# A three-stage kernel on one core: the stores of g and of the x2 rows are issued by SyncE instead of GpSimd

## The diff under test

SyncE now walks through `schedule()` as the compute engines do. At every second tile of g it waits for the pair and issues its store (`keep`); at every "ship" it issues what its own loop issued before (`after_group`). The last output tiles for the gates, the gate inputs 8 to 11, the four loads of w_out and the first four loads of g are bound to places of that order. In the second stage it stores the x2 rows of block t - 2 right ahead of the first load of g of block t, and those of the last two blocks behind all loads of g. GpSimd keeps none of these stores and forms its routing constants as soon as the attention is over.

```diff
--- before.py
+++ after.py
@@ -660,13 +660,10 @@
                 load_values(m)
             for f in range(WIN + 4, WIN + 8):
                 load_out_tile(f)
-            for m in (8, 9):
-                load_gates(m)
-            for f in range(WIN + 8, FT):
-                load_out_tile(f)
-            for m in (10, 11):
-                load_gates(m)
-            for m in range(PAIRS, NB * PAIRS, 2):
+
+            def after_group(t, g):
+
+                m = t * PAIRS + 2 * g
                 later = [u for u in (m + PAIRS, m + PAIRS + 1) if u < NB * PAIRS]
                 for u in later:
                     load_keys(u)
@@ -677,6 +674,12 @@
                     if u + PAIRS < NB * PAIRS:
                         load_gates(u + PAIRS)
 
+            def keep(t, pair):
+                sp.wait_ge(g_ready, t * FT + 2 * pair + 2)
+                sp.dma_start(g_kept[t][:, pair * 2 * BLK:(pair + 1) * 2 * BLK],
+                             g_full[:, 2 * pair % RING:2 * pair % RING + 2, :].rearrange("p a n -> p (a n)"))\
+                    .then_inc(g_stored[pair % PAIR_SLOTS], 16)
+
             def load_out(n):
 
                 if n == 0:
@@ -722,14 +725,40 @@
                     for n in range(4):
                         load_expert(e + 1, n)
 
-            for n in range(4):
-                load_out(n)
-            for i in range(TILES // 2):
+            for what, *a in schedule():
+                if what == "ship" and a[0] > 0:
+                    after_group(*a)
+                elif what == "up":
+                    if a[1] % 2 == 1:
+                        keep(a[0], a[1] // 2)
+                    if a == [0, 2]:
+                        for f in range(WIN + 8, FT - 1):
+                            load_out_tile(f)
+                        for m in range(2 * PAIRS, 3 * PAIRS):
+                            load_gates(m)
+                    if a == [0, 4]:
+                        load_out_tile(FT - 1)
+                elif what == "settle" and a == [ALL_STEPS - 1]:
+                    for n in range(3):
+                        load_out(n)
+                elif what == "split_out":
+                    if a == [6]:
+                        load_out(3)
+                    elif a in ([9], [13]):
+                        for i in (0, 1) if a == [9] else (2, 3):
+                            load_g(i)
+
+            for i in range(4, TILES // 2):
+                t, pair = divmod(i, FT // 2)
+                if pair == 0 and t > 1:
+                    for s in range(ST):
+                        store_rows(sp, t - 2, s)
                 load_g(i)
                 if i in FIRST_LOADS:
                     load_expert(0, FIRST_LOADS.index(i))
-            for s in range(ST):
-                store_rows(sp, NB - 1, s)
+            for t in (NB - 2, NB - 1):
+                for s in range(ST):
+                    store_rows(sp, t, s)
             for s in range(ST):
                 sp.wait_ge(first_rows_in[s], 16)
             expert_turns(sp, turn)
@@ -779,12 +808,6 @@
                 nc.gpsimd.tensor_tensor(lo, raw, hi.bitcast(F32), ALU.subtract).then_inc(w_lo_done, 1)
                 if j % 4 == 3 and g + 2 < WPC:
                     load_weights(g + 2)
-
-            def keep(t, pair):
-                pool.wait_ge(g_ready, t * FT + 2 * pair + 2)
-                pool.dma_start(g_kept[t][:, pair * 2 * BLK:(pair + 1) * 2 * BLK],
-                               g_full[:, 2 * pair % RING:2 * pair % RING + 2, :].rearrange("p a n -> p (a n)"))\
-                    .then_inc(g_stored[pair % PAIR_SLOTS], 16)
 
             def route_constants():
 
@@ -818,11 +841,7 @@
             load_weights(1)
             for j in range(FT):
                 split_weights(j)
-            for what, *a in schedule():
-                if what == "up" and a[1] % 2 == 1:
-                    keep(a[0], a[1] // 2)
-                if what == "up" and a == [NB - 1, 0]:
-                    route_constants()
+            route_constants()
 
             def expert_rest(e, n, q):
                 g = e * 4 + n
@@ -863,9 +882,6 @@
 
                 return perm[:, ST * e + s:ST * e + s + 1]
 
-            for t in range(NB - 1):
-                for s in range(ST):
-                    store_rows(pool, t, s)
             pool.wait_ge(perm_ready, 1)
             for s in range(ST):
                 pool.wait_ge(x2_stored[s], 16 * (NB - 1))
```

## What the kernel has to compute

```python
state = f[:, :, t, :, None] * state + einsum('bhd,bhe->bhde', k[:, :, t], v[:, :, t])   # t = 0 .. 767, f = sigmoid(f_logit)
y[:, :, t] = einsum('bhd,bhde->bhe', q[:, :, t], state)
x = y.transpose(0, 2, 1, 3).reshape(3072, 384)
h = x @ w_in                                  # 384 x 2048
g = maximum(0.01 * h, h)
x2 = g @ w_out                                # 2048 x 384
logits = x2 @ w_gate                          # 384 x 8; (token, expert) pairs in falling order,
                                              # at most 384 tokens an expert
out[tokens of e] = maximum(x2[tokens of e] @ w1[e], 0) @ w2[e]     # 384 x 1024 x 384, for 8 experts
```

## The kernel as it stood

| | before |
|---|---|
| median of 3 runs | 852.96 us (851.31 to 854.39) |
| the profiled execution's own time | 854.27 us |
| its span in the profile | 852.5 us |
| mean granted TensorE clock | 0.985 |
| PE busy (matmul) | 822.7 us, 96% |
| DVE busy | 476.9 us, 56% |
| ACT busy | 358.2 us, 42% |
| POOL busy | 227.4 us, 27% |
| queue of SyncE's DMAs (q1, hardware) | 80.40 MB, 33.6% of 16 engines |
| queue of GpSimd's DMAs (q0, software) | 41.89 MB, 13.8% of 16 engines |

### One profiled run, no edit

How to read it: one execution, slowest core, us unless ns; L and a number is a source line. 1 busy time by engine, 2 the same in 40 slices (tenths; PEclk the granted TensorE clock), 3 DMA queues, 4 the chain that set the end, 5 groups by cost and what they waited for, 6 DMA issues and landing times.

```text
span 852.5 us, 16562 instructions
## 1 busy us (share of the span) xinstructions
PE 822.7 (96%) x6413; PEld 756.2 (89%) x6413; DVE 476.9 (56%) x1148; ACT 358.2 (42%) x742; POOL 227.4 (27%) x221
## 2 busy tenths in 40 slices
PE   6789999999999999999999999999999999999995
PEld 5677888898888889889999898999999999999995
DVE  8576666666766634547888887887712212212220
ACT  5554555555555434432333432333224544444431
POOL 5730111100111111210000000000036778677731
PEclk8889999999999999999999999999999999999998
DMA  8844545555454436643644643443143554545500
GB/s 237 215 146 142 144 146 157 155 168 148 145 144 131 130 116 227 195 161 109 208 128 115 192 121 94 140 140 95 46 158 115 169 185 146 190 140 175 175 28 28
DMA packets 59974, 123.68 MB, mean 145 GB/s; under 512 B 8336, under 2 KB 37392, under 8 KB 59904
## 3 DMA queue, kind: packets, MB, share of 16 engines
q1 hardware_dynamic: 49152, 80.40, 33.6%
q0 software_dynamic: 10368, 41.89, 13.8%
q10 hardware_dynamic: 384, 0.44, 0.2%
HBM read 83.37 MB, written 34.60 MB: 138 GB/s over the span
## 4 chain that ended last, share of the span: by engine, by line
PE 84%; DVE 3%; ACT 1%; DMA 1%; issue 1%; SPq 0%; POOL 0%; ACTq 0%; DVEq 0%
PE ps_h L1518 15%; PE ps_h L1520 13%; PE ps_h L1519 13%; PE ps_heads L1518 4%; PE ps_heads L1520 4%; PE ps_heads L1519 4%; PE ps_gate L1571 3%; PE ps_u L1518 3%; PE ps_heads L1467 3%; PE ps_gate L1518 3%; PE ps_u L1519 3%; PE ps_u L1520 2%; PE ps_gate L1520 2%; PE ps_gate L1519 2%; PE ps_k L1646 2%; PE ps_y L1493 2%
## 5 line engine op out<-in xcount | busy, mean ns | idle before, releaser
L1518 PE MATMUL ps_h<-x_hi,w_hi 128*128 128x384 f32 x576 | 203.7, 354 | 4.3 <-DVE x_lo L1146 3.8
L1520 PE MATMUL ps_h<-x_hi,w_lo 128*128 128x384 f32 x576 | 195.2, 339 | 0.0
L1519 PE MATMUL ps_h<-x_lo,w_hi 128*128 128x384 f32 x576 | 195.2, 339 | 0.0
L982 ACT ACTIVATE g_hi<-qk 128x384 fp32r<-128x384 f32 x128 | 67.1, 525 | 158.6 <-PE ps_h L1520 82.1
L1518 PEld LDWEIGHTS ps_h<-x_hi,w_hi 128*128 128x128 f32 x576 | 108.7, 189 | 28.0 <-issue 21.3
L1151 DVE TENSOR_TENSOR w_raw<-ps_h,w_raw 128x384 f32<-128x384 f32 x128 | 71.2, 557 | 107.2 <-ACT w_raw L952 106.3
L785 POOL DMA_DIRECT2D g_kept<-w_raw x64 | 34.7, 542 | 290.5 <-DVE w_raw L1151 290.4
L952 ACT ACTIVATE w_raw<-ps_h 128x384 f32<-128x384 f32 x128 | 62.6, 490 | 110.3 <-PE ps_h L1520 109.0
L1519 PEld LDWEIGHTS ps_h<-x_lo,w_hi 128*128 128x128 f32 x576 | 108.9, 189 | 0.0
L1520 PEld LDWEIGHTS ps_h<-x_hi,w_lo 128*128 128x128 f32 x576 | 108.7, 189 | 0.0
L831 POOL TENSOR_TENSOR w_lo<-w_raw,w_hi 128x1536 fp32r<-128x1536 f32 x28 | 98.1, 3515 | 38.8 <-ACT w_hi L1028 38.7
(11 more groups left out here) (228 smaller groups left out, 1606.1 us busy)
## 6 DMA issues: line engine op xcount, KB each, us to landing
g_kept<-w_raw POOLq DMA_DIRECT2D x64, 384.0 KB, 3.0
qk<-g_kept SPq DMA_DIRECT2D x64, 384.0 KB, 3.3
w_raw<-w SPq DMA_DIRECT2D x32, 768.0 KB, 4.5
qk<-qkf SPq DMA_DIRECT2D x64, 144.0 KB, 3.8
vals<-v SPq DMA_DIRECT2D x32, 144.0 KB, 2.9
qk<-qkf SPq DMA_DIRECT2D x60, 72.0 KB, 2.5
x_rows<-cum_rel POOLq DMA_DIRECT2D x21, 192.0 KB, 4.2
xT<-y_pair SPq DMA_DIRECT2D x46, 72.0 KB, 3.0
```

What stands on the lines that cost most here:

```text
L982: nc.scalar.activation(g_hi[:, n % GB, :], g_raw[:, slot, n % 2 * BLK:(n % 2 + 1) * BLK], ACT.Copy)\
L1518: nc.tensor.matmul(to, a_hi, b_hi, start=start, stop=False)
L1519: nc.tensor.matmul(to, a_hi, b_lo, start=False, stop=False)
L1520: last = nc.tensor.matmul(to, a_lo, b_hi, start=False, stop=stop)
```

## Expected

The prediction took TensorE to bound the kernel where the change acts, busy for 309.56 of 310 us from 90 to 400 us. With 0 removed and 0 added on its path, it forecast 852.8 us, no change, range 849.5 to 856.0 us.

## Timing with the edit

Change in run time: -0.38%.

The changed kernel took 850.21 us (median of 12 runs, 847.85 to 851.75) against 852.42 us (12 runs, 850.47 to 854.39) of the kernel before. The ratio is 0.9962, with a 95% interval of 0.9951 to 0.9973: faster by about 3.2 us (2.3 to 4.2 us). The two medians themselves lie 2.2 us apart and the two means 2.9 us, so the size of the gain is known to about 1 us. The profiled execution took 850.29 us, its span is 848.6 us.

What follows compares the result with a forecast made beforehand.

Steps and rivals of the forecast that it cites:

- no store is waited for in the steady part: From 90 to 400 us TensorE is busy 309.56 of 310 us; none of its waits leads back to a store.
- SyncE's added waits have slack: Ring of g: place wanted again after some 15 us, landing 3.0 us, SyncE delay at most 5 us; about 7 us left.
- The feared late keys and gates: SyncE held at one wait: last six blocks each 1 to 2 us late, 9 us, 862 us; slower by over 0.3%: 0.17.
- The waits of the opening: 3.8 us for x_lo and 2.0 us in turning w_out end before the first g store; the change doesn't reach them.
- what isn't on TensorE's path can't move the end: Whole kernel: the effect was summed on TensorE's path alone, giving 852.8 us, no change; within 0.3% had chance 0.68.
- 0 removed, 0 added: On TensorE's path: the sum of what the change takes away and adds, giving no change, 852.8 us.
- short gaps between matmuls: TensorE gaps that no wait row names: only way to be faster, a microsecond or two; faster by over 0.3%: 0.15.
- frees nobody by being free: From 90 to 400 us GpSimd is busy only 33.8 of 310 us, so taking 64 + 21 DMA issues off it helps nobody.
- the 0.32 that was given to both together: Whole kernel: chances of 0.15 for faster by over 0.3% and 0.17 for slower by over 0.3%.

## Afterwards

### Why the prediction of no change was wrong

The prediction was 852.8 us, no change. The time of 850.21 us lies in its range of 849.5 to 856.0 us, but the kernel is faster beyond doubt: ratio 0.9962 (0.9951 to 0.9973), about 3.2 us. That the range held is owed to its width and to no term of the sum. The main cause is a DRAIN, an instruction with which GpSimd closes the program behind all compute: it took 5.948 us before and 4.315 us after, so 1.6 us of the gain. With the stores of g on SyncE, it is the 21 stores of x2 rows that make the difference: with them alone put back on GpSimd, the DRAIN took 6.030 us and the kernel 851.22 us, ratio 0.9979 (0.9967 to 0.9991). The rest, about 1.4 us, goes with the 64 stores of g. Of it 0.5 to 0.6 us is a block of y that reaches ScalarE earlier; the remainder has no cause that was shown.

**That no store is waited for in the steady part: right.** TensorE was busy for 309.56 of the 310 us from 90 to 400 us before the change, and for 309.88 us after it. No wait of TensorE for a store was there to be taken away.

**That SyncE's added waits have slack: right.** With all stores left on GpSimd and only the new order of SyncE's loads and ships, the kernel took 852.46 us, ratio 0.9996 (0.9985 to 1.0007). The feared late keys and gates, 9 us, didn't come. The waits of the opening change from one execution to the next: the first profile of the kernel before had none for a tile of w_out, its second had two, of 2.4 and 2.2 us, and the changed kernel's had two, of 2.2 and 2.6 us. All end before the first store of g.

**That what isn't on TensorE's path can't move the end: wrong, and this is the step that failed.** The sum, "0 removed, 0 added", was made on TensorE's path, and the kernel doesn't end there. The last activation began at 842.80 us, the last scatter was landed at about 846 us, and the span ended at 852.5 us. Those last 6 us are one DRAIN of GpSimd, 5.948 us before and 4.315 us after, 1.633 us less. The prediction's one way to be faster, short gaps between matmuls, isn't this either. The DRAIN is in no row of busy time, but the gap between the last row of the timeline and the end of the span was there to be read. That the stores act through the DRAIN is shown by two pairs of kernels that differ only in the 21 stores of x2 rows, issued by GpSimd or by SyncE:

| stores of g on | DRAIN, x2 stores on GpSimd | on SyncE | difference | difference of the ratios, x 852 us |
|---|---|---|---|---|
| SyncE | 6.030 us | 4.315 us | -1.715 us | 0.9962 - 0.9979: -1.4 us |
| GpSimd | 5.948 us | 9.215 us | +3.267 us | 1.0037 - 0.9996: +3.5 us |

The intervals of the ratios leave 1.4 us on the first difference and 1.6 us on the second. The sign turns with the DRAIN, and the time follows each way. With only the x2 stores moved, the kernel became slower than before: 855.59 us, ratio 1.0037 (1.0022 to 1.0053).

**That GpSimd, being idle, "frees nobody by being free": wrong in a small term.** What counted by these traces was not GpSimd's 0.54 us for an issue but the 384 KB of the store beside other transfers. Near 93 us a store of g was in flight with the pieces of y that ScalarE needed, which took 3.1 to 4.6 us to land; in the changed kernel the store stands behind them in one order, they took 2.4 to 3.2 us, and 0.5 to 0.6 us came to TensorE at that place in all four profiled kernels that have the stores of g on SyncE and the tiles where they were (the changed one, the one with the x2 stores put back on GpSimd, and two with 85 DMAs of 1 or 8 KB added on GpSimd). In the kernel before, profiled a second time, in the one with only the new order and in the one with only the x2 stores moved, it is gained by none. The changed kernel and the one with only the x2 stores moved differ in who issues the stores of g and in when GpSimd forms its routing constants; the two with small DMAs form them as late and gain it too, so it is the stores. That the two transfers slow each other while both are in flight is read from these times; no run moved this one store alone.

**What stays open of the second half.** With the stores of x2 rows on GpSimd, moving those of g to SyncE is worth 0.9996 - 0.9979 = 0.0017, or 1.4 us give or take 1.4, while the DRAIN hardly differs (5.948 and 6.030 us). With the stores of x2 rows on SyncE it is worth 1.0037 - 0.9962 = 0.0075, or 6.4 us, of which the DRAIN is 9.215 - 4.315 = 4.9 us, so 1.5 us are left. Taken over all runs, the mean span less the DRAIN is 844.5 to 845.4 us in the kernel before, the one with only the new order and the one with only the x2 stores moved, and 843.4 to 844.4 us in the four of the last paragraph that have the stores of g on SyncE. So about 1.4 us outside the DRAIN do belong to the stores of g, and 0.5 to 0.6 us of them are the shipped block.

For the rest the clock is a candidate. Behind the routing's waits of 1.5 us near 480 or 510 us the granted clock fell from 2.4 to 1.2 GHz for 3.4 us in 4 of the 5 profiles with the stores of g on GpSimd, and in none of the 6 with them on SyncE; near 512 us such a stretch set the kernel with only the new order back by 1.2 us. But the stores were over by 380 us, no run shows how they would reach that stretch, and the kernel before had none in its second profile. The mean clocks of all runs don't bear it out clearly: 0.9857, 0.9862 and 0.9866 in three sets of 29, 18 and 13 runs of the kernel before, 0.9878 in the changed one, 0.9872 with only the stores of g moved, 0.9870 and 0.9867 with the small DMAs added. With the DRAIN taken off, that is 16.8 to 18.4 us at half clock in the three sets of the kernel before and 15.8 to 18.3 us in the others. So the clock may give anything from nothing to 1 us, and the sum of the known parts, 1.6 + 0.6 = 2.2 us, stays at the lower end of the measured 2.3 to 4.2 us.

**What stays open of the DRAIN.** Its length is the same to the nanosecond whenever GpSimd's DMAs are the same, and 85 one-element memsets that GpSimd runs beside them don't change it. It doesn't grow with the number of DMAs (137 gave 5.948 us in the kernel before and 4.236 us where 85 of them were small), nor with packets (5248 gave 6.030 us, 6624 gave 4.236 us), nor with bytes (41.89 MB gave 5.948 us, 37.76 MB gave 9.215 us). Its rule wasn't found, and so nothing in the profile before could have told its sign for this change. What could have been read is that 5.9 us stood there, and that the change takes 85 of the 137 DMAs from the engine that spends them; that calls for a chance of a gain or a loss well above the 0.32 that was given to both together.

### What to carry to other kernels

Read the end of a program as a stage of its own: from the last work of TensorE to the end of the span, with the closing instruction of each queue. A change to what GpSimd's queue carries can move that end by microseconds either way though no engine waits for it. Measure each part of such a change and the whole: here moving the stores of g alone changed the time by -1.8 us, moving those of x2 rows alone by +3.2 us, and both together by -3.2 us. Where small transfers are waited for and one of hundreds of KB is not, try the large one behind them in one queue's order: here that gave 0.5 to 0.6 us at one place.

### What the runs showed of the hardware

The closing DRAIN of GpSimd took 4.236, 4.315, 5.948, 6.030 or 9.215 us, depending on which DMAs GpSimd had issued, most of them hundreds of microseconds earlier. SyncE's took 0.139 us in the kernel before.

A store of g, 384 KB, landed in 3.0 to 3.1 us (medians of the five profiles) when GpSimd issued it and in 2.6 to 2.7 us (six profiles) when SyncE did. The Trainium skill ("DMA: Bandwidth & Descriptors", section "Specifications") gives a first-byte latency of about 1 us by the way of GpSimd and 0.6 us by that of SyncE, so a difference of 0.4 us; the 0.3 to 0.5 us between these medians agree with that, though nothing here measures the first byte by itself.

In three more kernels GpSimd writes one element (a memset) at the places where it issued stores before. Added to the changed kernel, 21 or 85 of them gave 844.69 and 844.39 us; 21 added to the kernel with only the x2 stores on SyncE gave 850.85 us. Each is 4.7 to 5.8 us faster than the kernel that it was made from. The three have a new tensor `mark` of 88 floats a partition ahead of log_f and of all tiles behind it. In the changed kernel the starts of matmuls from 690 to 820 us lie 171.9 ns apart in the mean, as they did before the change; with the 21 memsets added it is 170.3 ns. Busy time of the engines from 700 to 760 us in the changed kernel (window, its length, busy us and instructions of PE, PEld, DVE, ACT and POOL, granted clock, DMA share, GB/s):

```profile
700.00:760.00 60.00, 60.00 (x351) 59.76 (x350) 14.22 (x26) 27.74 (x42) 45.06 (x22) 1.00 0.55 165
```

and with the 21 memsets:

```profile
700.00:760.00 60.00, 60.00 (x354) 59.77 (x353) 12.64 (x23) 26.82 (x42) 46.04 (x24) 1.00 0.54 168
```

At the same clock three matmuls more are done. At the last activation this kernel is 6.5 us ahead of the changed one, 5.8 us of it gained behind 110 us. The memsets come too late to do it: the gain grows steadily from 100 us on, also in the two kernels that have no memset in the place of a store ahead of 400 us, and the kernels without `mark` show none of it. The three also have one semaphore more; the two kernels with small DMAs added have four more, at the same place of the list, and keep 171.9 ns. What remains is the place of the tiles in SBUF, moved by 352 bytes. No run moved them alone, so that is argued and not shown. The gain is nearly twice that of the change that was studied.
